# Seven weights loaded during attention: halves of 1 MB in every unit instead of 2 MB in every other unit

## The edit

In unit u (1 to 14) half a weight of 1 MB is begun behind that unit's loads: the first half of a weight in an odd unit, the second in an even one. TensorE's waits count both halves. The bytes, the order of the weights and their places stay.

```diff
+            def weight_half(p, i):
+                half = (4 if p[0] == "w1" else 8) // 2
+                sp.dma_start(w_sb[p][:, half * i:half * (i + 1), :],
+                             t[p[0]][p[1], 128 * half * i:128 * half * (i + 1), :]
+                             .rearrange("(c p) f -> p c f", p=128)).then_inc(l_w[p], 16)
+
             for u in range(NU + 2):
                 if u < NU:
                     queries_keys(u)
...
                 if 1 <= u <= NU:
                     values(u - 1)
-                if (i := turn_of(u, 3, 2, NEARLY)) is not None:
-                    weight(pieces[i])
+                if 1 <= u <= 2 * NEARLY:
+                    weight_half(pieces[(u - 1) // 2], (u - 1) % 2)
...
-                                pe.wait_ge(l_w[p], 16 * (NC if p == pieces[11] else 1))
+                                pe.wait_ge(l_w[p], 16 * (NC if p == pieces[11] else 2 if p in pieces[:NEARLY] else 1))
...
-                            pe.wait_ge(l_w[p], 16)
+                            pe.wait_ge(l_w[p], 32 if p in pieces[:NEARLY] else 16)
```

## The program it belongs to

```python
# attention, per batch and head: queries and keys of 32 global + 512 local tokens
out_g = softmax(q_g @ k_all.T / 8) @ v_all                   # 32 global queries see all
out_l = softmax([q_l @ k_g.T / 8, band(q_l @ k_l.T / 8)]) @ [v_g, v_l]   # band: |i - j| <= 32
x = concat(out_g, out_l)                                     # 2304 tokens x 512
# soft mixture: 8 experts with 4 slots each
logits = x @ phi                                             # 2304 x 32
slot_in = softmax(logits, 0).T @ x                           # 32 x 512
slot_out[e] = relu(slot_in[e] @ w1[e]) @ w2[e]               # w1[e] 512x1024, w2[e] 1024x512: 2 MB each
x = softmax(logits, 1) @ slot_out
# feed-forward
y = relu(x @ w_in) ** 2 @ w_out                              # 512x2048, 2048x512
```

## The kernel as it stood

| what | value |
|---|---|
| time, median of 3 runs | 439.58 us (438.51 to 440.81) |
| the profiled execution's own time | 439.44 us |
| its span | 437.6 us |
| TensorE (matmul) busy | 370.3 us, 85% |
| VectorE busy | 198.1 us, 45% |
| ScalarE busy | 176.3 us, 40% |
| read from and written to HBM | 67.04 MB and 4.46 MB |
| seven weights in attention, each | 2048 KB |

### One profiled run, no edit

One profiled execution on the slowest core, in us unless ns is written; L12 is line 12 of the kernel. 1 busy time (PEld: TensorE's weight loads), 2 busy tenths in 40 slices (PEclk: granted clock), 3 DMA queues, 4 the chain that ended last, 5 costly groups with the idle time before them and its releaser, 6 DMA issues.

```text
span 437.6 us, 10338 instructions
## 1 busy us (share of the span) xinstructions
PE 370.3 (85%) x4406; PEld 271.4 (62%) x4421; DVE 198.1 (45%) x416; ACT 176.3 (40%) x499; POOL 16.9 (4%) x22
## 2 busy tenths in 40 slices
PE   2587877787687759995575999999999999999997
PEld 1365465464465643321154888888888888888885
DVE  1366455554464663521387743444444444444230
ACT  0785456453744211012293734334434434434220
POOL 1100100000100000000004000000000000000000
PEclk9999899896989988999866999999999999999999
DMA  8929958794874997999910010000000000001001
GB/s 288 414 90 342 373 233 295 295 359 163 314 255 175 323 402 265 352 388 407 397 43 1 0 49 0 24 25 24 26 24 24 25 24 26 24 0 49 1 27 46
DMA packets 25854, 72.17 MB, mean 165 GB/s; under 512 B 2128, under 2 KB 2384, under 8 KB 25296
## 3 DMA queue, kind: packets, MB, share of 16 engines
q1 hardware_dynamic: 25808, 71.51, 44.1%
HBM read 67.04 MB, written 4.46 MB: 163 GB/s over the span
## 4 chain that ended last, share of the span: by engine, by line
PE 76%; DMA 8%; DVE 6%; issue 6%; ACT 3%; SPq 2%; ACTq 0%; DVEq 0%
PE bank L579 14%; PE bank L580 14%; PE bank L581 14%; PE bank L298 4%; DMA w_in<-w_in 4%; PE bank L308 4%; PE bank L474 4%; PE bank L322 3%; PE bank L554 3%; DMA q_sb<-qT 2%; PE bank L347 2%; PE bank L374 2%; PE bank L335 2%; PE bank L502 2%; PE bank L292 1%
## 5 line engine op out<-in xcount | busy, mean ns | idle before, releaser
L579 PE MATMUL bank<-w_hi,h_hi 128*128 128x512 f32 x272 | 108.7, 400 | 7.6 <-DVE h_lo L927 7.5
L580 PE MATMUL bank<-w_lo,h_hi 128*128 128x512 f32 x272 | 107.5, 395 | 0.0
L581 PE MATMUL bank<-w_hi,h_lo 128*128 128x512 f32 x272 | 107.2, 394 | 0.0
L686 ACT ACTIVATE relu_sb<-bank 128x512 f32<-128x512 f32 (+1 forms) x72 | 41.3, 573 | 109.2 <-PE bank L554 109.2
L925 DVE CAST h_hi<-sq_sb 128x512 fp32r<-128x512 f32 (+1 forms) x72 | 34.0, 472 | 105.7 <-ACT sq_sb L690 105.7
L579 PEld LDWEIGHTS bank<-w_hi,h_hi 128*128 128x128 f32 x272 | 52.0, 191 | 16.6 <-DVE h_lo L927 8.3
L581 PEld LDWEIGHTS bank<-w_hi,h_lo 128*128 128x128 f32 x272 | 51.9, 191 | 11.3
L580 PEld LDWEIGHTS bank<-w_lo,h_hi 128*128 128x128 f32 x272 | 52.3, 192 | 8.4
L927 DVE TENSOR_TENSOR h_lo<-sq_sb,h_hi 128x512 fp32r<-128x512 f32 (+1 forms) x72 | 47.7, 663 | 2.5
L690 ACT ACTIVATE sq_sb<-relu_sb 128x512 f32<-128x512 f32 (+1 forms) x72 | 43.8, 608 | 6.3 <-DVE h_lo L927 4.0
L595 ACT ACTIVATE p_sb<-bank,stat 128x128 f32<-128x128 f32 x128 | 45.9, 391 | 0.0
(11 more groups left out here) (134 smaller groups left out, 334.3 us busy)
## 6 DMA issues: line engine op xcount, KB each, us to landing
w<-w SPq DMA_DIRECT2D x11, 2048.0 KB, 12.9
v_sb<-v SPq DMA_DIRECT2D x16, 896.0 KB, 6.8
w<-w SPq DMA_DIRECT2D x8, 1024.0 KB, 12.4
k_sb<-kT SPq DMA_DIRECT2D x16, 336.0 KB, 6.9
y<-y_sb SPq DMA_DIRECT2D x17, 256.0 KB, 2.0
q_sb<-qT SPq DMA_DIRECT2D x16, 256.0 KB, 6.0
w_raw<-w_out SPq DMA_DIRECT2D x4, 1024.0 KB, 19.8
w_in<-w_in SPq DMA_DIRECT2D x4, 1024.0 KB, 15.0
```

Source lines behind the costliest of these rows:

```text
L579: pe.matmul(y[:], hh, wh, start=(f == 0), stop=False)
L580: pe.matmul(y[:], hh, wl, start=False, stop=False)
L581: ins = pe.matmul(y[:], hl, wh, start=False, stop=(f == 15))
L686: act.activation(relu_sb[j % 2][:, 0:2 * w], bank[4 + j % 3][:, 0:2 * w], ACT.Relu).then_inc(s_relu, 1)
```

## A guess before measuring

The prediction took attention's two-unit cycle to be bounded by its load burst's length; 2.1 us less from the last burst and 1 us more from later queries gave about 1 us gained, 438.4 us, range 435.0 to 442.5 us.

## Timing with the edit

New time over old: 1.0077, so slower.

The changed kernel takes 443.08 us (median of 20 runs, 436.72 to 445.06) and the kernel before 438.66 us (median of 20 runs, 435.08 to 443.35). The ratio is 1.0077, with a 95% interval of 1.0041 to 1.0113: slower by about 0.8%. Medians here are over all runs, while the ratios and their intervals weigh only the fast runs (those within 1.5% of their kernel's fastest), so a ratio can differ by some tenths of a per cent from the quotient of two medians.

What follows compares the result with a forecast made beforehand.

Steps and rivals of the forecast that it cites:

- the end of attention's last burst: End of attention: the last burst carries 1 MB, not 2, ends some 3 us sooner, and the 2.14 us stop goes.
- the stop takes in the later queries: Attention cycles: TensorE's stop after a burst absorbs most of the query delay, leaving 0 to 1 us per cycle, about 1 in all.
- the cycle of two units: Attention: SyncE waits at v for a buffer, then begins about 5 MB at once; the burst's length bounds the cycle.
- The price of 1 MB: Query loads in attention: 1 MB of weight in front makes them land about 3 us later, 3.1 us at 339 GB/s.
- the sum: Whole kernel: 2.1 us less from the last burst, 1 us more from later queries, about 1 us gained.
- The halves begun before the third unit: Start of attention: the two early weight halves fall ahead of loads thought to have slack; no size given.
- the slow side: Units 5, 9 and 13: stops do not absorb later queries, 2.5 to 3 us each, 445 us; slower by over 0.5%: chance 0.25.

## Review

### Why the prediction was wrong

The prediction was about 1 us faster, 438.4 us, because the end of attention's last burst would come sooner and later queries would be absorbed by a stop of TensorE. Measured were 443.08 us against 438.66 us, and 441.04 us against 438.57 us in a second comparison.

**The main cause.** The change begins 1 MB of weight directly in front of the keys and queries of each odd unit (a unit is a pair of heads of one batch), and TensorE waits longer for these queries. With that one half begun behind them instead, everything else of the change kept, the kernel took 438.65 us against 441.04 us for the change in the same comparison and 438.57 us for the kernel before. With whole weights of 2 MB begun there it took 453.84 us. TensorE's waits for queries in these profiles were 3.0 us (half behind), 11.1 us (the change; 14.4 us in its first profile) and 28.2 us (2 MB); before, they were 3.0 us. The start at unit 1, the size and the number of transfers are not it: the kernel of 438.65 us has all three, and splitting alone gave 438.24 us.

**The step that failed: that the stop takes in the later queries.** The prediction took the cycle of two units, from one load of v that waits for a buffer to the next, to be bounded by the length of its burst of loads, and counted 1 us in all for the later queries: TensorE would stand anyway until the burst ends. That holds only where a stop as long as the delay follows before the next v is released. By the beginnings of the loads of v in the two traces, the cycle of unit 5 went from 13.44 us (31.99 to 45.43) to 16.04 us (32.38 to 48.42): all of the 2.6 us by which the queries landed later. The one stop in that part before was short, the first of these two (start us, length us, what; the second is that of unit 13's cycle):

```profile
41.35 0.97 issue
...
117.48 3.08 issue
```

The first of them went, but the 64 score products behind the wait ran at a lower clock and took 1.83 us instead of 1.09 us, and with the mask product about as much was lost again. In the cycle of unit 9 (66.20 to 82.74, then 67.09 to 85.71) 16.54 us became 18.62 us: 2.1 us lost of the 4.2 us that the queries were late, because the stop of 2.72 us did go. In that of unit 13 it was 0.3 us (18.33 to 18.64), where a stop of 3.08 us shrank to 0.99 us. The sum is 5.0 us, not 1. In a second profile of the changed kernel the three cycles were 4.2 and 0.8 us longer and 0.5 us shorter than before, 4.5 us in all (17.62, 17.37 and 17.86 us). So the stops did absorb in units 9 and 13, and the largest loss in both profiles is that of unit 5.

The two cycles between them were 2.1 and 1.0 us shorter in the pair of traces (2.9 and 0.7 us in the second profile), so these traces show less than the medians. At least part of that is the trace of before: in the profile of the kernel that splits the weights and loads in the old order, these two took 19.83 and 19.25 us, where the trace of before has 20.77 us for each. Against that profile, the five cycles of the change are 4.8 and 3.9 us longer in all.

**The slack was there to be read.** From the release of v to the next odd unit's scores TensorE has 6.3 us of matmul work in units 5 and 9, and the queries took 7.10 and 7.97 us to land before the change: it already waited 1.1 and 1.9 us. There was nothing to hide another megabyte in. The prediction saw that these loads ended on the chain and did not hold them against that work. Units 7, 11 and 15 have the logits and slot products in between; they did not wait with 1 MB in front, and did with 2 MB.

**The price of 1 MB** was put at 3.1 us; the landings in units 5 and 9 came 2.6 and 4.2 us later in one profile, 2.8 and 1.5 us in the other, so its size was about right. Part of the 4.2 us is SyncE itself, shown in its queue after the change (start us, us, issue):

```profile
67.09 0.33 SPq L214 DMA_DIRECT2D v_sb<-v  x1
67.46 1.84 SPq L221 DMA_DIRECT2D w<-w  x1
69.40 0.41 SPq L202 DMA_DIRECT2D k_sb<-kT  x1
69.86 0.43 SPq L205 DMA_DIRECT2D q_sb<-qT  x1
```

The queries' load begins 2.77 us after v instead of 2.11 us (66.20 to 68.31 before); in the second profile it was 2.00 us. It then lands later behind the half. The Trainium skill, "DMA: Bandwidth & Descriptors", section "Queues, rings and completion order", says that each DMA engine consumes the descriptors of a ring in order; the later landings, by 1.5 to 4.2 us, agree.

**A cost that the sum left out: TensorE's clock.** The first stretch is the kernel before from the beginning of unit 9's scores, the second the same work after the change, behind a wait of 6.3 us (length; PE, PEld, DVE, ACT, POOL busy; clock; DMA share; GB/s):

```profile
74.60:77.11 2.51, 2.29 (x73) 1.37 (x76) 0.51 (x1) 0.00 (x0) 0.00 (x0) 1.00 0.99 388
```

```profile
79.23:83.09 3.86, 3.20 (x73) 2.22 (x78) 0.57 (x1) 0.00 (x0) 0.18 (x1) 0.57 0.81 305
```

The granted clock is 0.57 where it was 1.00, that is mostly the 1.2 GHz level instead of 2.4 GHz, and the same 73 matmuls take 3.20 us of busy time instead of 2.29 us. So this wait cost about 0.9 us beyond itself. Behind the other two waits of this trace, of 3.9 us (unit 5) and 4.2 us (unit 13), the clock was 0.61 and 0.57 for the next 3.8 us. The Trainium skill, "TensorE: Matmul & The Clock Gate", section "HAM oscillation — how this bites in real kernels", describes waits for DMA after which the next products start at the low clock; this trace agrees, with 0.57 to 0.61.

**What held.** The last burst did end sooner. The stretch from the release of v to the first weight behind attention, before and then after the change:

```profile
121.80:142.40 20.60, 16.69 (x439) 11.49 (x442) 11.87 (x32) 9.72 (x43) 0.75 (x1) 0.95 0.65 227
```

```profile
124.10:142.10 18.00, 15.85 (x439) 11.04 (x442) 11.83 (x32) 9.66 (x44) 0.75 (x1) 1.00 0.59 204
```

It is 2.6 us shorter, near the 2.1 us predicted; in the second profile of the changed kernel it was 1.3 us shorter (19.31 us). The halves begun before the third unit cost little, as predicted: the first blocked load of v began at 32.38 and 32.66 us instead of 31.99 us. What the shorter end is worth in the time is not shown: the kernel that keeps it and begins the half behind the queries came out at a ratio of 0.9958 (0.9916 to 1.0001) to before, that is between nothing and 0.8% faster. The way named for the slow side was the right one: the units 5, 9 and 13 wait. Its 445 us was too long by 1.9 us against the first median and 4.0 us against the second.

**What stays open.** A second profile of the changed kernel (442.45 us) reached the first weight behind attention at 142.78 us, near the 142.07 us of the first (438.63 us), but the experts' first product at 166.84 us against 162.76 us (163.51 us before). So 3.4 us of the spread between these two executions arise between attention and the experts; whether the change has a part in that was not tried. Nor is it settled why the 1 MB cost 4.4 us by the medians of the first comparison and 2.5 us by those of the second.

### What to carry to other kernels

Before a bulk transfer is moved in a queue of loads, look at what will lie behind it: compare, for the load behind, the time from the moment the queue is released to its landing with the work that the engine has until it needs it. Here 7 to 8 us of landing stood against 6.3 us of work, so 1 MB ahead showed at once, while the same megabyte behind the small loads cost nothing that could be measured. A stop elsewhere absorbs a delay only in the cycles where it comes before the next release and is long enough; check it cycle by cycle. Here the cycles with stops of about 3 us took in much of the delay, the one with a stop of 0.97 us none. And ask what clock follows a new wait: here it was 0.57 to 0.61 behind waits of 3.9 to 6.3 us.

### What the hardware showed that was not expected

Beginning one of the fourteen transfers of 1 MB held SyncE's queue for 0.43 to 0.64 us in eleven cases and for 1.28 to 1.84 us in three. The longest, at 67.46 us, delayed the loads behind it, but in the second profile of the same kernel the same transfer took 0.43 us. Splitting seven transfers of 2 MB into fourteen of 1 MB, with the order kept, changed the time by a ratio of 1.0005 (0.9965 to 1.0045). And the loss grew faster than the megabytes: 1 MB in front of the odd units' queries cost about 2.5 us (441.04 against 438.57 us), 2 MB 15.3 us (453.84 us). With it the units that wait went from three to six and the waits from 11.1 to 28.2 us; the 2 MB kernel also lacks the lighter last burst.
